# Remainder products of 64 rows: paired in the halves of the array, or run over 128 rows

**Trace summary.** One profiled execution on the slowest core, in us unless ns is written; L12 is line 12 of the kernel. 1 busy time (PEld: TensorE's weight loads), 2 busy tenths in 40 slices (PEclk: granted clock), 3 DMA queues, 4 the chain that ended last, 5 costly groups with the idle time before them and its releaser, 6 DMA issues. The chain is left out here.

```text
span 1008.2 us, 16419 instructions
## 1 busy us (share of the span) xinstructions
PE 935.1 (93%) x4941; PEld 737.4 (73%) x4942; DVE 401.7 (40%) x769; ACT 282.0 (28%) x592; POOL 278.9 (28%) x279
## 2 busy tenths in 40 slices
PE   0999999846999999999995999999999999999998
PEld 0898888734788788777773777777777777777775
DVE  8388888961232222322335542222222222222221
ACT  3334444321222322222223332222222222222211
POOL 7134344652765666530005002002002002000000
PEclk9999999967999999999996999999999999999999
DMA  6445489238677888573102001001001001000000
GB/s 233 118 123 161 147 248 245 68 123 253 201 241 225 265 259 256 161 233 110 47 32 71 1 1 32 27 1 31 26 0 31 26 0 31 26 0 1 27 1 26
DMA packets 55170, 103.48 MB, mean 103 GB/s; under 512 B 5920, under 2 KB 41120, under 8 KB 54368
## 3 DMA queue, kind: packets, MB, share of 16 engines
q0 software_dynamic: 20080, 57.55, 18.9%
q1 hardware_dynamic: 30960, 38.01, 11.9%
q10 hardware_dynamic: 4096, 7.51, 2.5%
HBM read 86.53 MB, written 16.32 MB: 102 GB/s over the span
## 5 line engine op out<-in xcount | busy, mean ns | idle before, releaser
L1455 PE MATMUL p_v<-wt 128*128 (+1 forms) x576 | 164.4, 416 | 0.0
L1455 PE MATMUL p_g<-wt 128*128 (+1 forms) x576 | 160.1, 409 | 2.3 <-issue 2.3
L1417 DVE TENSOR_TENSOR gh<-p_v,sg 128x512 f32<-128x512 f32 x72 | 49.8, 691 | 265.5 <-PE p_v L1455 253.2
L1455 PEld LDWEIGHTS p_v<-wt 128*128 128x128 f32 x576 | 102.1, 187 | 57.3 <-issue 43.1
L1455 PEld LDWEIGHTS p_g<-wt 128*128 128x128 f32 x576 | 105.6, 189 | 44.6 <-issue 28.9
L130 POOL TENSOR_TENSOR wt<-raw,wt 128x2048 f32 (+5 forms) x26 | 101.3, 3904 | 66.8 <-DMA wt<-in_w 46.9
L1177 PE MATMUL ep_h<-wt,exh 128*128 x310 | 99.9, 420 | 2.0 <-DVE exl L1104 2.0
L1467 PE MATMUL p_o<-wt,ghh 128*128 128x320 f32 x288 | 96.1, 334 | 0.4 <-DVE ghl L1419 0.4
L1311 POOL DMA_INDIRECT yg<-ys_sorted,keep_pos x24 | 23.4, 973 | 259.8 <-PE gp_x L1444 252.9
L1363 ACT CAST ghh<-gh 128x512 fp32r<-128x512 f32 x72 | 44.6, 620 | 173.2 <-DVE gh L1417 173.2
L1360 ACT ACTIVATE sg<-p_g 128x512 f32<-128x512 f32 x72 | 43.1, 598 | 168.0 <-PE p_g L1455 168.0
(11 more groups left out here) (224 smaller groups left out, 1477.6 us busy)
## 6 DMA issues: line engine op xcount, KB each, us to landing
wt<-in_w POOLq DMA_DIRECT2D x8, 1280.0 KB
raw<-in_w POOLq DMA_DIRECT2D x7, 1280.0 KB, 15.9
wt<-in_w POOLq DMA_DIRECT2D x8, 1024.0 KB
raw<-in_w POOLq DMA_DIRECT2D x7, 1024.0 KB, 12.3
kv<-in_kv ACTq DMA_DIRECT2D x20, 320.0 KB, 3.1
xin<-xs_sorted SPq DMA_DIRECT2D x32, 192.0 KB, 4.8
ys_sorted<-ey SPq DMA_DIRECT2D x31, 192.0 KB, 1.9
ktk<-in_k SPq DMA_DIRECT2D x24, 180.0 KB
```

Of the source, the lines that this page charges most:

```text
L1417: nc.vector.tensor_tensor(h[f % 2][:], p_v[:], sg[f % 2][:], ALU.mult).then_inc(h_done, 1)
L1455: last = nc.tensor.matmul(bank[:], w, x.rearrange("p u t -> p (u t)"), start=(i == 0), stop=(i == len(pairs) - 1))
```

**Timings so far.**

| | before |
|---|---|
| time, median of 3 | 1004.59 us |
| span of the profiled execution | 1008.2 us |
| PE busy | 935.1 us (93%), 4941 instructions |
| PEld (weight loads) busy | 737.4 us (73%) |
| DVE busy | 401.7 us (40%) |
| ACT busy | 282.0 us (28%) |
| POOL busy | 278.9 us (28%) |
| gated stage, PE from 850 to 1000 us | 150.00 of 150.00 us busy, granted clock 1.00 |
| experts, PE from 280 to 540 us | 249.18 of 260.00 us busy, granted clock 0.98 |
| L1455 p_v, p_g | 576 matmuls each, mean 416 and 409 ns |
| L1178 (64 rows, experts) | 62 matmuls, mean 502 ns |
| L889 (router's logits) | 150 matmuls, 50 of them of 64 rows |

**Task.**

```python
# experts: d_model 320, d_ff 1024
logits = x @ w_gate
h = np.maximum(x[mask] @ w1[e], 0.0)
ye = h @ w2[e]
out[mask] = gate_w[mask, None] * eom[mask, e, None] * ye
# gated: d_model 320, d_ff 1536
gate = 1.0 / (1.0 + np.exp(-(x @ w_gate)))
val = x @ w_val
return (gate * val @ w_out).astype(np.float32)
```

**Change tried.** The router's logits and the experts' last product of layer 1 now read all 128 rows. For the router the other 64 rows of the weights are set to zero; in the experts the other half holds the low part of the weights, so the small term low*low comes in. In the gated stage the value's columns of the remainder block are stacked the other way round, low part in rows 0 to 63 and high part in rows 64 to 127, and the gate's and the value's 64-row products are issued one behind the other after both main parts, the gate's in rows 0 to 63 and the value's in rows 64 to 127. gate_done is therefore signalled after the value's main part. PE's loop over tiles takes two tiles a turn, and the parity of the buffers is a constant in place of a register.

```diff
--- before.py
+++ after.py
@@ -227,6 +227,7 @@
         @block.gpsimd
         def _(pool):
             nc.gpsimd.memset(keep.zrow[:], 0.0).then_inc(pool_c, 1)
+            nc.gpsimd.memset(keep.wr[0:P - REM, KF, :], 0.0)
             nc.gpsimd.memset(keep.ident[:], 0.0).then_inc(pool_c, 1)
             nc.gpsimd.memset(maskf[:], 0.0).then_inc(pool_c, 1)
             nc.gpsimd.memset(selr[:], 0.0).then_inc(pool_c, 1)
@@ -885,8 +886,7 @@
 
                 pe.wait_ge(xt_copied, slot + 2)
                 for k in range(KF + 1):
-                    r0 = 0 if k < KF else P - REM
-                    last = nc.tensor.matmul(p_lg, xt[r0:P, k, :], keep.wr[r0:P, k, :], start=(k == 0), stop=(k == KF))
+                    last = nc.tensor.matmul(p_lg, xt[:, k, :], keep.wr[:, k, :], start=(k == 0), stop=(k == KF))
                 last.then_inc(lg_done, 1)
 
             def unit(c, b, par, last=False):
@@ -1175,7 +1175,7 @@
                     cols += [(xl[:, k, :], k * F1) for k in range(KF)] + [(xh[:, KF, :], L1REM)]
                     for i, (lhs, col) in enumerate(cols):
                         nc.tensor.matmul(p_h[n][:], lhs, wt[:, bass.ds(at + (col + n * HW), HW)], start=(i == 0), stop=False)
-                    nc.tensor.matmul(p_h[n][:], xl[0:REM, KF, :], wt[0:REM, bass.ds(at + (L1REM + n * HW), HW)],
+                    nc.tensor.matmul(p_h[n][:], xl[:, KF, :], wt[:, bass.ds(at + (L1REM + n * HW), HW)],
                                      start=False, stop=True).then_inc(l1_done, 1)
 
             def h_transposes(t):
@@ -1390,7 +1390,9 @@
                     last = nc.vector.tensor_tensor(group(gl[:, k, :], g), group(graw[k], g), group(gh[:, k, :], g).bitcast(F32), ALU.subtract)
                 last.then_inc(low_done, 1)
                 dve.wait_ge(rem_copied, g + 1)
-                nc.vector.tensor_tensor(rem[REM:P], group(grem, g)[REM:P], rem[REM:P].bitcast(F32), ALU.subtract).then_inc(low_done, 1)
+                for a, rows in ((0, slice(REM, P)), (1, slice(0, REM))):
+                    last = nc.vector.tensor_tensor(rem[rows, a:a + 1, :], group(grem, g)[rows, a:a + 1, :], rem[rows, a:a + 1, :].bitcast(F32), ALU.subtract)
+                last.then_inc(low_done, 1)
                 raw, high, low = out_rows(g)
                 nc.vector.tensor_tensor(low, raw, high.bitcast(F32), ALU.subtract).then_inc(low_done, 1)
 
@@ -1447,13 +1449,17 @@
             def hidden(bank, T, par, col):
 
                 cols = slice(col, col + P)
-                pairs = [(gh[:, k, cols], xh[:, bass.ds(par, 1), k, :]) for k in range(KF)]
-                pairs += [(gl[:, k, cols], xh[:, bass.ds(par, 1), k, :]) for k in range(KF)]
-                pairs += [(gh[:, k, cols], xl[:, bass.ds(par, 1), k, :]) for k in range(KF)]
-                pairs += [(gh[:, KF, cols], xh[:, bass.ds(par, 1), KF, :]), (gh[0:REM, KF, cols], xl[0:REM, bass.ds(par, 1), KF, :])]
+                pairs = [(gh[:, k, cols], xh[:, par, k, :]) for k in range(KF)]
+                pairs += [(gl[:, k, cols], xh[:, par, k, :]) for k in range(KF)]
+                pairs += [(gh[:, k, cols], xl[:, par, k, :]) for k in range(KF)]
+                pairs += [(gh[:, KF, cols], xh[:, par, KF, :])]
                 for i, (w, x) in enumerate(pairs):
-                    last = nc.tensor.matmul(bank[:], w, x.rearrange("p u t -> p (u t)"), start=(i == 0), stop=(i == len(pairs) - 1))
-                return last
+                    nc.tensor.matmul(bank[:], w, x, start=(i == 0), stop=False)
+
+            def last_rows(bank, T, par, col, r0):
+
+                w, x = gh[r0:r0 + REM, KF, col:col + P], xl[r0:r0 + REM, par, KF, :]
+                return nc.tensor.matmul(bank[:], w, x, start=False, stop=True)
 
             def outputs(T, f):
                 n = T * FB + f
@@ -1469,8 +1475,7 @@
                     last = nc.tensor.matmul(p_o[b][:], hl[f % 2][:, tok], oh[:, f, :], start=False, stop=(f == FB - 1))
                 last.then_inc(o_done, 1)
 
-            def tile(T, last=False):
-                par = T & 1
+            def tile(T, par, last=False):
                 pe.wait_ge(xh_done, T * KB + KB)
                 pe.wait_ge(xl_done, T * KB + KB)
                 for f in range(FB):
@@ -1479,9 +1484,11 @@
                         pe.wait_ge(high_done, f // GW + 1)
                         pe.wait_ge(low_done, 3 * (f // GW + 1))
                     pe.wait_ge(sig_done, n + 1)
-                    hidden(p_g[f % 2], T, par, f * P).then_inc(gate_done, 1)
+                    hidden(p_g[f % 2], T, par, f * P)
                     pe.wait_ge(h_done, n + 2)
-                    hidden(p_v, T, par, F2 + f * P).then_inc(val_done, 1)
+                    hidden(p_v, T, par, F2 + f * P)
+                    last_rows(p_g[f % 2], T, par, f * P, 0).then_inc(gate_done, 1)
+                    last_rows(p_v, T, par, F2 + f * P, REM).then_inc(val_done, 1)
                     if not last and f in X_AT:
                         x_transposes(T + 1, X_AT.index(f))
                     if f:
@@ -1495,10 +1502,11 @@
                     last = nc.tensor.transpose(x_bank(0, k)[:, b * P:(b + 1) * P], yg[b][:, k * P:(k + 1) * P], identf[:])
                     if b == B - 1:
                         last.then_inc(xt_done, 1)
-            tile(0)
-            with pe.Fori(1, NTILE - 1) as T:
-                tile(T)
-            tile(NTILE - 1, last=True)
+            tile(0, 0)
+            with pe.Fori(0, (NTILE - 2) // 2) as i:
+                tile(i * 2 + 1, 1)
+                tile(i * 2 + 2, 0)
+            tile(NTILE - 1, 1, last=True)
             outputs(NTILE - 1, FB - 1)
```

**Predicted.** TensorE was taken to bound the expert and gated stages, so the time between matmul starts counts. From 1004.6 us, less 26 (experts), 41 (gated) and 3 (router), plus 1, came 935.6: 936 us predicted, between 918 and 960.

**After the run.** The edit saved 5.8% of the run time.

The changed kernel took 947.99 us (median of four runs, 944.67 to 949.42) against 1004.89 us for the kernel before beside it: a ratio of 0.942, 95% interval 0.939 to 0.945, or 57 us less. The execution profiled is the one that took 944.67 us; its span is 943.1 us.

The account below looks back on a forecast made before the run.

Parts of the forecast that it names:

- the experts' term: Expert stage: 62 steps around 64-row products vanish, 0.31 us each, up to 0.5; 19 to 31 us saved, say 26.
- The three terms: Savings forecast in three stages: experts 26 us, gated stage 41 us, router 3 us.
- The gated stage: Back-to-back 64-row products save 0.47 to 0.67 us in each of 72 blocks: 34 to 48 us, say 41.
- both parts: Gated block: the two products pay the step in and out once, and the second adds nothing if the halves run together.
- its doubt: Gated block: the second 64-row product might add about 0.2 us if its weights come behind the first's.
- the case that came true: Gated stage: the halves run together and the second product adds nothing; 0.67 us saved a block, 48 us in all.
- The router: Router: its 25 small 64-row products, run over 128 rows, add perhaps 3 us of saving.
- The small terms: Later sigmoid under 1 us, only at the very end; extra VectorE piece some 0.2 us; loop unrolling nothing.
- the strongest way to slower: Gated stage: halves save nothing, later gate makes TensorE wait 0.5 us a block, 36 us; about 1012 us; slower 0.02.
- The unrolling of TensorE's loop: TensorE's loop over tiles in the gated stage, two tiles a turn: taken as worth nothing.

**Why the prediction was right in the sum, and wrong in the experts' term.**

936 us was forecast, 948 measured, inside 918 to 960 and 12 us above the forecast; nearly all of that is the experts' term. The three terms, one by one.

The gated stage was forecast to save 41 us. It saved about 41.7, the router's part included: with the experts' product alone put back to 64 rows, the kernel still took only 963.4 us against 1005.1, and by the trace 72 blocks at 0.61 us are 44, as is the difference of the whole stage (455.0 to 411.0 us). This is the main cause of the measured gain. A gated block went from 6.20 to 5.59 us. The reason is the change of shape: a 64-row matmul between 128-row ones starts 0.33 us behind its forerunner, and the next one 0.44 us behind it, for 0.23 us between two plain ones (measured in the experts before). With both 64-row products side by side but in the same 64 rows, a block took 5.80 us and the kernel 961.5 us; in the two halves they started 10 ns apart, the block took 5.59 us and the kernel 948.0. So two thirds of the block's gain are the shared step and one third is the halves working together. It is the change that costs, not the 64 rows: a second product in the same half added only 0.21 us to the block, no more than a plain one. The forecast had both parts, and its doubt, whether the second product adds 0.2 us, is settled: in the other half it adds nothing. That the 41 us fit so closely is in part luck. The forecast put a plain product at 0.215 us, so that each 64-row one was left with 0.67 us; the traces show seven plain ones in 1.61 us, 0.23 each, which leaves 0.56. And 41 was the middle between the second product costing 0.2 us and costing nothing; the case that came true stood at 48 us in its sum, 4 to 6 more than measured. The Trainium skill says the same under "TensorEngine Tiling (Array Packing)", Key Properties: a change of tiling mode drains TensorE, a change of tile doesn't, and tiles load weights and multiply in parallel. The trace agrees with both, as far as starts show it: 0.33 us and 0.44 us before and behind a 64-row product between full ones, and two of them 10 ns apart in the two halves.

The experts were forecast to save 26 us, and this is the term that was mis-sized: with their product alone back at 64 rows the kernel took 15.4 us more. Some 3 of the 11 us are the step itself. It was put at 0.31 us a half, and up to 0.5 us if the next half starts sooner too; a tile of two halves lost 0.73 us, 22.6 us for 31, because only the second half starts sooner, by 0.10 us. The larger part, some 7 us, was missed altogether: the experts' weights are made ready by GpSimd, which needed 28.1 us for an expert before the change and, in the same stretch, 28.5 us after it, with no wait for TensorE. Three tiles took 27.8 us before and 25.6 us after, so TensorE, which had gone at GpSimd's pace, caught up with it: two waits of 2.2 and 2.3 us for the low weights, where there were none. Behind the second the granted clock was half (1.2 for 2.4 GHz) for 3.4 us, in this execution; in three others with the same expert stage there were waits of 3.6 to 4.8 us in all and no drop. With most of one subtraction of GpSimd left out for the later experts, both waits were gone and the kernel took 942.0 us, 6.0 less, known to within some 4 us. The prediction had looked at TensorE's waits of before, and those can't show a wait that begins only when TensorE is faster. GpSimd's chain should have been set beside the forecast pace.

The router was forecast to save 3 us. With its product alone back at 64 rows the kernel took 947.2 us, the same as changed, within some 3.5 us. A unit of attention, one pass of that stage's loop, is 0.2 us longer then, and in three of five profiles with 128 rows the stage was 2.1 to 3.6 us shorter than in the three with 64. So the term had the right size in the stage, and whether it reaches the end of the kernel stays open.

The small terms: that the sigmoid comes later cost nothing in the blocks. It starts at 735.98 us behind the pair at 735.45, the product on VectorE starts at 736.77 and takes 0.69, and the next value product begins only at 739.34, so there are 1.9 us to spare; in the whole kernel TensorE waited 0.5 us for it, once. That a later gate would make TensorE wait 0.5 us in every block was the strongest way to slower, and it didn't come. The unrolling of TensorE's loop, taken as nothing, was nothing: alone it gave 1004.9 us against 1005.1.

**What to carry to other kernels.**

Count the changes of shape on TensorE, not the rows: a single 64-row product in a stream of 128-row ones cost here 0.56 us, more than a full product's 0.23, since the stream stops on both sides of it. Where the other rows can hold zeros or a harmless term, running over all rows is better than pairing in the halves: the gated stage done so took 936.2 us for 948.0. And before a gain is multiplied by the number of tiles, set the new pace beside the engine that feeds the stage, even where it was never waited for: here three tiles fell from 27.8 to 25.6 us, and GpSimd needed 28.

**What the runs showed of the hardware.**

Two 64-row products in the two halves of the array started 10 ns apart, and their weight loads too (735.44 and 735.45 us); in the same half the loads were 0.11 us apart and the products 0.33. The weight loads of the kernel with the pair:

```profile
735.44 0.18 PEld L1462 LDWEIGHTS p_g<-wt 64*128 64x128 f32 x1 [0.35 <-issue]
735.45 0.18 PEld L1462 LDWEIGHTS p_v<-wt 64*128 64x128 f32 x1
735.87 0.19 PEld L1473 LDWEIGHTS p_o<-wt,ghh 128*128 128x128 f32 x1 [0.24 <-issue]
```

The step shows as idle time of the weight loads, 0.35 us into the shape and 0.24 us out of it, which no semaphore ended. Where the shape stays, the next load starts ahead of its matmul and during the one before: with both products over 128 rows the second load starts at 738.24 us and its matmul at 738.47. Across the step it didn't: load and matmul both start at 735.44 into the shape and at 735.87 out of it. The same page of the Trainium skill, "TensorEngine Tiling (Array Packing)", gives under Theoretical Speedup up to a factor of two where a dimension is 64 or less. For the two products alone that holds (10 ns apart), but with one pair at a time the two steps took more than it gave, and 128 rows were 0.17 us a block faster.

A wait of 2.28 us of TensorE, ended at 344.69 us, was followed by 3.4 us at half the clock (0.50 from 346 to 349 us), while the first one, 2.22 us, ended at 316.24 us, was not (1.00 from 316 to 322 us), nor was one of 2.23 us in the kernel with the gated stage over 128 rows. What tells them apart wasn't tried.
